# Chunked attention ahead of two feed-forward layers: odd chunks' score and value products in the off-diagonal 64x64 quarters of TensorE, with a second PSUM bank

### What does this kernel compute?

```python
chunk = 64
q_c, k_c, v_c = (a.reshape(B, H, nc, chunk, D) for a in (q, k, v))
scores = scale * np.matmul(q_c, k_c.transpose(0, 1, 2, 4, 3))
scores = scores - np.max(scores, axis=-1, keepdims=True)
attn = np.exp(scores)
attn = attn / (np.sum(attn, axis=-1, keepdims=True) + 1e-09)
out = np.matmul(attn, v_c)
...
x = np.ascontiguousarray(attn_out.transpose(0, 2, 1, 3)).reshape(B * S, H * D)
h = np.maximum(x @ w_in, 0.0)
x = h * h @ w_out
...
g = x @ w_gate
silu = g * (1.0 / (1.0 + np.exp(-g)))
return silu * (x @ w_val) @ w_out
```

### Which lines change?

The eight chunks of a head are split into even (b = 0) and odd (b = 1) ones. Even chunks stay on the diagonal quarters. For odd chunks the results go to the other half of the partitions, `half(h2 ^ b)`, and to a second PSUM bank: the scores and the value results of a unit now fill the first half of two banks each. The batch is issued in the order even head 0, even head 1, odd head 0, odd head 1. V is loaded so that the odd chunks of a head stand on the other 64 partitions (four loads for a unit where there were two, with the same bytes). VectorE's and ScalarE's reads of these banks take 4 chunks from each of the two. In the tiles' loop scores and value results share the two banks, so a score batch also waits for `x_lo`, the cut of the previous unit's values; in the first tile the values use two of the accumulator banks.

```diff
--- before.py
+++ after.py
@@ -170,10 +170,19 @@
         assert 8 * KB <= BASE1 and at + END2 <= nc.sbuf_usable_end
 
 
-        acc = [ctx.enter_context(nc.psum_tensor(f"acc{i}", [P, COLS], F32)) for i in range(4)]
+        acc_all = ctx.enter_context(nc.psum_tensor("acc", [P, 4, COLS], F32))
         hb = [ctx.enter_context(nc.psum_tensor(f"hb{i}", [P, COLS], F32)) for i in range(2)]
-        ab = [ctx.enter_context(nc.psum_tensor(f"ab{i}", [P, COLS], F32)) for i in range(2)]
-        score_bank, result_bank = ab
+        ab_all = ctx.enter_context(nc.psum_tensor("ab", [P, 2, COLS], F32))
+        acc = [acc_all[:, i, :] for i in range(4)]
+        ab = [ab_all[:, i, :] for i in range(2)]
+
+        HALF = COLS // 2
+        two_banks = lambda a: a[:, :, 0:HALF].rearrange("p b (g k) -> p b g k", k=CHUNK)
+        scored = ab_all
+        weighed = lambda ahead: acc_all[:, 1:3, :] if ahead else ab_all[:, :, :]
+        slots = lambda a: a.rearrange("p (b g k) -> p b g k", b=2, k=CHUNK)
+        tokens = lambda a: a.rearrange("p (g b k) -> p b g k", b=2, k=CHUNK)
+        QUADRANTS = [(b, h2) for b in range(2) for h2 in range(2)]
         turn_bank = acc[0]
 
         def sem(name):
@@ -286,13 +295,14 @@
             def load_v(n, place, c):
                 if not isinstance(n, int) or n >= 2:
                     sp.wait_ge(attn, n - 1)
-                for h2 in range(2):
-                    head, rows = 2 * c + h2, vn[half(h2), c % 2, :].rearrange("r (g d) -> r g d", d=D)
+                for b, h2 in QUADRANTS:
+                    head = 2 * c + h2
+                    rows = vn[half(h2 ^ b), c % 2, :].rearrange("r (g b d) -> r g b d", b=2, d=D)[:, :, b, :]
                     if place is not None:
-                        src = of_tile(v)[place[0], place[1], head].rearrange("(g r) d -> r g d", r=CHUNK)
+                        src = of_tile(v)[place[0], place[1], head].rearrange("(g b r) d -> b r g d", b=2, r=CHUNK)[b]
                     else:
-                        src = left(v)[head].rearrange("b r d -> r b d")
-                    sp.dma_start(rows, src).then_inc(v_loaded[c % 2], 32)
+                        src = left(v)[head].rearrange("(g b) r d -> b r g d", b=2)[b]
+                    sp.dma_start(rows, src).then_inc(v_loaded[c % 2], 16)
 
             def serve(n, here, after):
 
@@ -466,15 +476,18 @@
 
 
 
-            def before_score(n):
+            def before_score(n, ahead=False):
                 pe.wait_ge(qk_turned, 2 * (n + 1))
                 if counted(n):
                     pe.wait_ge(sm_shift, n)
+                if not ahead:
+                    pe.wait_ge(x_lo, n)
 
             def score(n):
-                for g in range(GROUPS):
-                    for h2 in range(2):
-                        mm = nc.tensor.matmul(score_bank[half(h2), chunk(g)], qt[half(h2), chunk(g)],
+                for g2 in range(GROUPS // 2):
+                    for b, h2 in QUADRANTS:
+                        g = 2 * g2 + b
+                        mm = nc.tensor.matmul(scored[half(h2 ^ b), b, chunk(g2)], qt[half(h2), chunk(g)],
                                               kt[half(h2), chunk(g)], start=True, stop=True)
                 mm.then_inc(scores, 1)
 
@@ -495,11 +508,11 @@
                 if counted(n):
                     pe.wait_ge(x_lo, n)
 
-            def weigh(n, c):
-                for g in range(GROUPS):
-                    for h2 in range(2):
-                        mm = nc.tensor.matmul(result_bank[half(h2), chunk(g)], vn[half(h2), c % 2, chunk(g)],
-                                              pt[half(h2), chunk(g)], start=True, stop=True)
+            def weigh(n, c, ahead=False):
+                for g2 in range(GROUPS // 2):
+                    for b, h2 in QUADRANTS:
+                        mm = nc.tensor.matmul(weighed(ahead)[half(h2), b, chunk(g2)], vn[half(h2 ^ b), c % 2, chunk(2 * g2 + b)],
+                                              pt[half(h2 ^ b), chunk(GROUPS // 2 * b + g2)], start=True, stop=True)
                 mm.then_inc(attn, 1)
 
 
@@ -570,7 +583,7 @@
 
             pe.wait_ge(ready, 2)
             keep_warm(34)
-            before_score(0)
+            before_score(0, True)
             score(0)
             keep_warm(34)
 
@@ -585,7 +598,7 @@
 
             for n in range(UNITS):
                 if n + 1 < UNITS:
-                    before_score(n + 1)
+                    before_score(n + 1, True)
                     score(n + 1)
                 if n == 0:
                     keep_warm(4)
@@ -595,7 +608,7 @@
                 else:
                     keep_warm(8)
                 before_weigh(n, n)
-                weigh(n, n)
+                weigh(n, n, True)
                 if n > 0:
                     first_hidden(1, n - 1)
                 else:
@@ -709,11 +722,11 @@
                     act.wait_ge(attn, n)
                 nc.scalar.activation(pt[:, :], turn_bank[:, :], ACT.Copy).then_inc(pt_ready, 1)
 
-            def evac_x(n, b, c, stores):
+            def evac_x(n, b, c, stores, ahead=False):
                 act.wait_ge(attn, n + 1)
                 if c == 0:
                     act.wait_ge(mid_stored[b], 16 * stores + 16)
-                nc.scalar.activation(x[:, b, 0, c, :], result_bank[:, :], ACT.Copy).then_inc(x_hi, 1)
+                nc.scalar.activation(tokens(x[:, b, 0, c, :]), two_banks(weighed(ahead)), ACT.Copy).then_inc(x_hi, 1)
 
             def relu_square(t, f):
                 act.wait_ge(h_psum, F1 * t + f + 1)
@@ -752,7 +765,7 @@
                 evac_pt_ahead(n)
                 if n + 1 < UNITS:
                     exps(n + 1, PROB_AHEAD[(n + 1) % 2])
-                evac_x(n, 0, n, 0)
+                evac_x(n, 0, n, 0, True)
             for f in range(LAG):
                 relu_square(0, f)
             with act.Fori(0, PAIRS) as j:
@@ -873,16 +886,19 @@
 
             groups = lambda a: a[:, :].rearrange("p (g k) -> p g k", k=CHUNK)
             spread = lambda a: a[:, :].unsqueeze(2).to_broadcast([P, GROUPS, CHUNK])
+            by_bank = lambda a: a[:, :].rearrange("p (b g) -> p b g", b=2)
 
             def shift(n, prob):
                 dve.wait_ge(scores, n + 1)
-                nc.vector.tensor_reduce(top[:, :], groups(score_bank), AX.X, ALU.max).then_inc(sm_max, 1)
+                nc.vector.tensor_reduce(by_bank(top), two_banks(scored), AX.X, ALU.max).then_inc(sm_max, 1)
                 dve.wait_ge(sm_max, n + 1)
                 if not isinstance(n, int):
                     dve.wait_ge(pt_ready, n)
                 elif n >= 2:
                     dve.wait_ge(probs_turned, n - 1)
-                nc.vector.tensor_tensor(groups(prob), groups(score_bank), spread(top), ALU.subtract).then_inc(sm_shift, 1)
+                nc.vector.tensor_tensor(slots(prob[:, :]), two_banks(scored),
+                                        by_bank(top).unsqueeze(3).to_broadcast([P, 2, GROUPS // 2, CHUNK]),
+                                        ALU.subtract).then_inc(sm_shift, 1)
 
             def normalize(n, prob):
                 dve.wait_ge(sm_exp, n + 1)
@@ -906,9 +922,9 @@
                             turn = nc.vector.transpose(blocks(pt, h2, k, i), blocks(PROB, h2, i, k))
                 turn.then_inc(pt_ready, 1)
 
-            def cut_x(n, b, c):
+            def cut_x(n, b, c, ahead=False):
                 dve.wait_ge(x_hi, n + 1)
-                nc.vector.tensor_tensor(x[:, b, 1, c, :], result_bank[:, :], f32(x[:, b, 0, c, :]),
+                nc.vector.tensor_tensor(tokens(x[:, b, 1, c, :]), two_banks(weighed(ahead)), tokens(f32(x[:, b, 0, c, :])),
                                         ALU.subtract).then_inc(x_lo, 1)
 
             def square_cut(t, f):
@@ -955,10 +971,10 @@
                     turn_qk(n + 1, n + 1)
                 normalize(n, PROB_AHEAD[n % 2])
                 if n > 0:
-                    cut_x(n - 1, 0, n - 1)
+                    cut_x(n - 1, 0, n - 1, True)
                 if n + 1 < UNITS:
                     shift(n + 1, PROB_AHEAD[(n + 1) % 2])
-            cut_x(UNITS - 1, 0, UNITS - 1)
+            cut_x(UNITS - 1, 0, UNITS - 1, True)
             for f in range(LAG):
                 square_cut(0, f)
             with dve.Fori(0, PAIRS) as j:
```

### What does the profiler show before the change?

How to read it: one execution, slowest core, us unless ns; L and a number is a source line. 1 busy time by engine, 2 the same in 40 slices (tenths; PEclk the granted TensorE clock), 3 DMA queues, 4 the chain that set the end, 5 groups by cost and what they waited for, 6 DMA issues and landing times.

```text
span 1775.3 us, 27141 instructions
## 1 busy us (share of the span) xinstructions
PE 1724.9 (97%) x9576; PEld 1411.4 (80%) x9576; DVE 992.5 (56%) x1514; ACT 430.9 (24%) x696; POOL 483.9 (27%) x718
## 2 busy tenths in 40 slices
PE   6899999999999999999999999999999999999997
PEld 5678888888888888888888878877887788778875
DVE  5874756666475646465433455564556555555551
ACT  1222222222222222222222221132123212232121
POOL 5976766776677000000410010001000100000001
PEclk8999999999999999999999999999999999999999
DMA  8433434343343222120505465525543455435521
GB/s 177 132 93 112 109 111 106 92 133 96 110 113 110 50 52 44 42 43 1 202 27 146 123 219 145 153 78 189 157 147 103 161 149 155 130 90 152 146 73 40
DMA packets 266411, 200.13 MB, mean 113 GB/s; under 512 B 201504, under 2 KB 201504, under 8 KB 264224
## 3 DMA queue, kind: packets, MB, share of 16 engines
q1 hardware_dynamic: 247520, 132.17, 28.6%
q0 software_dynamic: 17600, 57.69, 9.9%
q10 hardware_dynamic: 1152, 8.39, 1.1%
HBM read 155.19 MB, written 42.99 MB: 112 GB/s over the span
## 4 chain that ended last, share of the span: by engine, by line
PE 92%; DVE 4%; issue 2%; SPq 1%; ACT 0%; POOL 0%; DMA 0%; DVEq 0%; ACTq 0%
PE acc L462 38%; PE hb L462 35%; PE ab L462 14%; PE ab L501 2%; PE ab L477 2%; SPq L277 1%; DVE tmp L917 1%; DVE hid L920 0%; DVE tmp L895 0%; POOL out L441 0%; DMA kn<-in_k 0%; PE acc L488 0%; SPq L295 0%; DVE y_out L1008 0%; DVE total L891 0%
## 5 line engine op out<-in xcount | busy, mean ns | idle before, releaser
L462 PE MATMUL hb<-x,w 128*128 128x512 f32 x1728 | 419.6, 391 | 8.7 <-DVE kt L872 6.7
L462 PE MATMUL acc<-hid,w 128*128 128x512 f32 x1728 | 424.4, 395 | 1.4 <-DVE hid L920 1.4
L462 PEld LDWEIGHTS hb<-x,w 128*128 128x128 f32 x1728 | 324.4, 188 | 78.1 <-DVE kt L872 7.6
L462 PEld LDWEIGHTS acc<-hid,w 128*128 128x128 f32 x1728 | 320.0, 188 | 70.6 <-issue 1.8
L462 PE MATMUL acc<-w,hid 128*128 128x512 f32 x1296 | 304.8, 390 | 5.4 <-DVE y_out L1008 3.5
L917 DVE TENSOR_TENSOR tmp<-tmp 128x512 f32<-128x512 f32 x144 | 120.2, 834 | 313.2 <-ACT tmp L722 294.8
L462 PEld LDWEIGHTS acc<-w,hid 128*128 128x128 f32 x1296 | 242.7, 188 | 58.8 <-ACT y_out L788 5.1
L441 POOL DMA_DIRECT2D out<-y_out x72 | 38.0, 530 | 829.7 <-ACT y_out L788 826.6
L462 PE MATMUL hb<-xc,w_slot 128*128 128x512 f32 x1008 | 248.1, 391 | 8.6 <-DVE gated L1037 4.9
L462 PE MATMUL ab<-xc,w_slot 128*128 128x512 f32 x1008 | 246.9, 390 | 0.0
L462 PEld LDWEIGHTS hb<-xc,w_slot 128*128 128x128 f32 x1008 | 188.9, 188 | 51.6 <-DVE gated L1037 6.6
(11 more groups left out here) (98 smaller groups left out, 1443.5 us busy)
## 6 DMA issues: line engine op xcount, KB each, us to landing
w_slot<-sums SPq DMA_DIRECT2D x384, 256.0 KB, 2.8
sums<-cut_out POOLq DMA_DIRECT2D x96, 256.0 KB, 2.9
vn<-in_v SPq DMA_DIRECT2D x72, 128.0 KB
out<-y_out POOLq DMA_DIRECT2D x72, 128.0 KB, 2.7
qn<-in_q SPq DMA_DIRECT2D x128, 64.0 KB
kn<-in_k SPq DMA_DIRECT2D x128, 64.0 KB
mid<-y_raw ACTq DMA_DIRECT2D x8, 1024.0 KB, 4.2
b_raw<-mid POOLq DMA_DIRECT2D x4, 2048.0 KB, 11.7
```

The lines of the kernel that those rows point to most:

```text
L462: mm = nc.tensor.matmul(dst, stat[a], mov[b], start=first and i == 0, stop=last and i == 2, skip_group_check=more)
```

### How long did it take before?

| | |
|---|---|
| time, median of 3 (lowest to highest) | 1776.87 us (1776.12 to 1779.88) |
| the profiled execution: time, span | 1777.41 us, 1775.3 us |
| TensorE (PE) busy | 1724.9 us, 97% of the span |
| VectorE (DVE) busy | 992.5 us, 56% |
| ScalarE (ACT) busy | 430.9 us, 24% |
| GpSimd (POOL) busy | 483.9 us, 27% |
| mean granted TensorE clock | 0.991 |
| chain that ended last, by engine | PE 92%, DVE 4%, issue 2%, SyncE's queue 1% |
| chain, score line L477; value line L501 | 2%; 2% |

### What was expected?

The prediction took TensorE as the bound where the change acts: 64 batches at 0.44 us give 28 us, eight more give 1 us, so 1777 - 29 = 1748 us, 8 times in 10 between 1741 and 1778.

### Faster or slower?

New time over old: 0.9841, so faster.

The changed kernel takes 1749.05 us (median of 4, 1746.65 to 1749.88) against 1776.49 us (median of 4, 1774.67 to 1779.88): a ratio of 0.9841, 95% interval 0.9823 to 0.9859, or 27.4 us (1.6%) less. The span of the profiled execution fell from 1775.3 to 1747.6 us.

What follows compares the result with a forecast made beforehand.

Steps and rivals of the forecast that it cites:

- What bounds the stretch: Steady part of the tiles' loop: TensorE sets the time, so a shorter score or value batch shortens the span nearly one for one.
- The reading of the starts: Score and value batches: records start in twos because two diagonal quarters work side by side, each held about 60 ns.
- the other reading: Same batches: twos are one fp32 product's two records, handed out every 60 ns; 1780 us; same 0.23, slower 0.09 overall.
- the prediction's other doubt: Same batches: two quarters sharing 64 rows take turns, batch stays 1.15 us; 1780 us; same 0.23, slower 0.09 overall.
- The size for a batch: Each score or value batch: 16 rounds become 8, saving 0.48 us, taken as 0.44 us because staggered starts may lengthen rounds.
- How many batches count: Of 72 batches, 64 in the tiles' loop count in full, 28 us; eight of the first unit group give 1 us.
- the prediction's sum of 29 us: Whole kernel: 28 us from the loop's batches and 1 us from the first unit group, taken off 1777 us.
- The costs off the path: Two more SyncE issues per value load, two-bank reads and one more wait lie off the path; no time charged.

### Why was the prediction right, and where it was off?

The prediction said 1748 us, faster. The kernel takes 1749.05 us instead of 1776.49. A batch below is the 16 products of 64x64 of two heads, scores or values, which leave 32 records; a unit is a score batch and a value batch. Even chunks of a head use the two diagonal quarters of TensorE's array; the change moves the odd ones to the two off-diagonal quarters.

**The main cause: four quarters of TensorE's array stream side by side where two did.** A plain fp32 product of 64x64 leaves two records, and each holds its quarter for about 60 ns. With two quarters in turn 32 records span 1.15 us, with four 0.69 us. What shows that it is the side-by-side work: with the same four quarters, banks, loads and waits, but the products in the order quarter after quarter, the batch took 1.54 us and the kernel 1808.43 us (one run); with all even chunks first and then all odd ones, 0.98 us and 1766.35 us. With the second bank alone, all products on the diagonal quarters, the batch stayed at 1.15 us and the kernel at 1778.19 us, a ratio of 1.0006 (0.9994 to 1.0018). The Trainium skill says (TensorEngine Tiling (Array Packing), Tiling Modes and there Key Properties) that in the mode with 64x64 tiles there are four, and that different tiles can load weights and multiply in parallel. The trace agrees: four records start every 60 ns where two did.

**What bounds the stretch: right.** The prediction took TensorE as the bound in the tiles' loop, so that a shorter batch counts one for one. From the loop's second score batch to its last value batch matmuls are in work in all of the 733.64 us before and in all of the 705.00 us after; a unit shrank from 18.93 to 18.02 us, 0.455 us for each of its two batches.

**The reading of the starts: right, and it was the step with the most doubt.** The records start in twos about every 60 ns. The prediction read them as two quarters side by side; the other reading was the two records of one product, handed out every 60 ns by TensorE's front, in which case more quarters would have given nothing. With the kernel before ordered so that one quarter works at a time, one record starts every 60 ns, the batch takes 1.90 us, and the kernel takes 1827.7 us (one run). TensorE's front can hand out more than the two quarters took: with four quarters four records start every 60 ns. That also rules out the prediction's other doubt, that two quarters that share 64 rows take turns.

**The size for a batch: 0.44 us predicted, 0.46 measured** (1.15 to 0.69). The prediction reckoned eight rounds of 60 ns less, 0.48 us, and gave back 0.04 for staggered starts. The stagger lengthened no round: with four quarters the steps to 8, 12 and 16 records in flight were complete at 202.95, 203.01 and 203.07 us, still about 60 ns apart.

**How many batches count: 64 in full and eight for 1 us predicted; the traces show 61 in full and nothing for the rest.** Until the second score batch of the loop TensorE waits for the first loads and for VectorE: that batch starts at 95.98 us before and at 97.20 us after. From it to the start of the last value batch there are 61 batches, and 61 x 0.455 = 27.8 us; the stretch is 28.6 us shorter. The other 0.8 us is the clock: the first of the 61 took 1.97 us before, behind a wait of 2.25 us for VectorE and at a granted clock of 0.50, the lower of its two levels, and 0.69 us in the changed kernel, at 1.00; that is 0.8 us beyond what the change gives a batch. The stretch from the last value batch on has the same length in both (945.4 and 945.3 us), though that batch too is 0.46 us shorter; what took this back is open. So the prediction's sum of 29 us stands against 28.6 us less in the loop, 0.8 of them from the clock, 1.2 us more ahead of it and no change behind it. That these ended within a few tenths of 28 us, and so near the forecast, is in part luck.

**The costs off the path: right in effect, for another reason.** The prediction held that the two added issues per value load lie off the path. At the start they don't: with these loads alone in the kernel before, the first product of the loop started 3.5 us later (57.81 against 54.30 us), while with the second bank and the two old loads it stood at 54.37 us. But the kernel with the loads alone took 1777.0 us, a ratio of 1.0002 (0.9991 to 1.0013): two waits for VectorE before 96 us, of 1.40 and 2.25 us, were gone. In the changed kernel the first product stands 5.3 us later (59.62 us), and 1.2 us of that are left at the second score batch. What makes these 1.2 us is open. With the loads alone that batch stood at 95.56 us and with the bank alone at 95.52 us, both earlier than before. The mean granted clock up to there was 0.86 in the changed kernel and 0.90 before, but how much of the 1.2 us that holds is not shown.

### What carries over to other kernels?

Where small products go out in a batch, count the records in flight in stretches of 10 ns: the size of the steps and the time between them suggest how many parts of the array work and how long each is held, and so what two more would give. An order that keeps one part at a time at work settles it; here the steps of two became steps of one. Then put neighbours in program order on different quarters; the order alone was worth 59 us here, between 1749 us with four quarters in turn and 1808 us with the same quarters one after another. Reckon the gain from the stretch in which TensorE never waits, not from all batches.

### What was not expected of the hardware?

In these traces TensorE does not start products strictly in program order when they use different quarters. With all even chunks ahead of all odd ones, 14 records were in flight in the middle of a batch, between plateaus of 8, and two records of a later line started at 22.00 us, ahead of four of an earlier line at 22.02 us. With the two diagonal quarters one after the other, three records of a later line started ahead of the last of an earlier line, the first of them at 23.86 and that last at 24.03 us. Each change of quarters hid about three rounds of 60 ns: one change of quarters in 32 records gave 1.90 us instead of 31 x 0.06 + 0.22 = 2.08 us, and three changes gave 1.54 us, the number worked out beforehand from that. Starts in program order could hide only one round at a change, the first record on the new quarter beside the last on the old one: an estimate of 2.02 and 1.90 us from the same numbers. The Trainium skill says in TensorE: Matmul & The Clock Gate, The mechanism (Part 3, on packing small matmuls), that matmuls start and end strictly in program order; for the starts of products on different quarters this case's traces show otherwise, and the measurement decides. Of the ends they show nothing, as the profile models them.
